# A gated scan with mixture of experts: chunk 0's transposed keys loaded from memory, and chunk 0's sums behind its scores and y

## What was changed

Chunk 0's `KS` is fetched from `kh_scratch` like the others, just ahead of chunk 1's; the four turns and ScalarE's copies are gone. On TensorE the sums of chunk 0 follow its y instead of preceding the scores of chunk 1, and the states for chunk 1 are turned behind the scores of chunk 2 (c = 1) instead of ahead of them. On VectorE all masks of chunk 1 come ahead of the first state update. The semaphores `ks_turned` and `ks_evac` are dropped.

```diff
@@ -371,6 +371,7 @@
             sp.wait_ge(s["kh_stored"], 16 * (NPC - 1))
             sp.wait_ge(s["kh_stored_last"], 16)
             sp.wait_ge(s["k_turned"], NG)
+            fetch_ks(0)
             fetch_ks(1)
             sp.wait_ge(s["ends_stored"], 16)
             fetch_decay(0)
@@ -666,13 +667,6 @@
                 k_piece(p)
 
 
-            act.wait_ge(s["kh_stored"], 16 * (NPC - 1))
-            act.wait_ge(s["k_turned"], NG)
-            for g in range(HG):
-                act.wait_ge(s["ks_turned"], g + 1)
-                act.activation(KS[:, 0, g * TG:(g + 1) * TG, :],
-                               bank[0][0:C, 0:TG * R].rearrange("p (n r) -> p n r", n=TG),
-                               ACT.Copy).then_inc(s["ks_evac"], 1)
             def rows_out(c, b):
 
                 act.wait_ge(s["y_turned"], B * c + b + 1)
@@ -1024,6 +1018,7 @@
                 if c < NC - 1:
                     if c == 0:
                         dve.wait_ge(s["kh_stored_last"], 16)
+                        masks(1)
                     for b in range(B):
                         own = slice(b * HM, (b + 1) * HM)
                         dve.wait_ge(s["sums_done"], B * c + b + 1)
@@ -1039,15 +1034,15 @@
                     for w, to in ((0, SA), (1, SJ)):
                         dve.tensor_tensor(to, SX, DC[0:HP, c % 2, :, w:w + 1].broadcast_to([HP, B * HM, 2, D]), ALU.mult)\
                            .then_inc(s["state_prod"], 1)
-                        if w == 0:
+                        if w == 0 and c >= 1:
                             masks(c + 1, [0])
                     dve.wait_ge(s["state_prod"], 2 * (c + 1))
                     if c >= 1:
                         dve.wait_ge(s["st_turned"], B * c)
                     dve.tensor_tensor(SN[:, :, 0], SA[:, :, 0], SJ[:, :, 1], ALU.add).then_inc(s["states_ready"], 1)
                     dve.tensor_tensor(SN[:, :, 1], SA[:, :, 1], SJ[:, :, 0], ALU.subtract).then_inc(s["states_ready"], 1)
-                    masks(c + 1, range(1, HG))
                     if c >= 1:
+                        masks(c + 1, range(1, HG))
                         scores_of(c - 1, [1])
                     dve.wait_ge(s["states_ready"], 2 * (c + 1))
 
@@ -1408,13 +1403,6 @@
             def group(c, g):
 
                 m = c * HG + g
-                if c == 0:
-                    if m >= 1:
-                        pe.wait_ge(s["ks_evac"], m)
-                    for j in range(TG):
-                        last = pe.transpose(bank[0][0:C, j * R:(j + 1) * R], KTc[:, g * TG + j, c, :],
-                                            ident[0:R, 0:R])
-                    last.then_inc(s["ks_turned"], 1)
                 if m == 2:
                     pe.wait_ge(s["safe_ready"], 1)
                 if m >= 3:
@@ -1453,33 +1441,41 @@
             pe.wait_ge(s["k_evac_late"], LATE)
             for g in range(HG):
                 group(0, g)
+            def chunk_sums(c):
+
+                pe.wait_ge(ks_loaded[c % 2], 16 * (c // 2 + 1))
+                for b in range(B):
+                    if c >= 1:
+                        pe.wait_ge(s["statex_ready"], B * (c - 1) + b + 1)
+                    for m in range(HM):
+                        for k in range(2):
+                            n = b * H + 2 * m + k
+                            last = pe.matmul(bank[3 + b][k * P // 2:k * P // 2 + DW, m * R:(m + 1) * R],
+                                             VVc[:, n, c, :], KS[:, c % 2, n, :], start=True, stop=True)
+                    last.then_inc(s["sums_done"], 1)
+
+            def turn_states(c):
+
+                pe.wait_ge(s["states_ready"], 2 * c)
+                for b in range(B):
+                    pe.wait_ge(s["y_evac"], B * (c - 1) + b + 1)
+                    for m in range(HM):
+                        last = pe.transpose(bank[5 + b][0:R, m * HP:(m + 1) * HP],
+                                            SN[:, b * HM + m].rearrange("p r d -> p (r d)"), ident[0:HP, 0:HP])
+                    last.then_inc(s["st_turned"], 1)
+
             for c in range(NC):
-                if c < NC - 1:
-                    if c == 0:
-                        pe.wait_ge(s["ks_evac"], HG)
-                    else:
-                        pe.wait_ge(ks_loaded[c % 2], 16 * ((c + 1) // 2))
-                    for b in range(B):
-                        if c >= 1:
-                            pe.wait_ge(s["statex_ready"], B * (c - 1) + b + 1)
-                        for m in range(HM):
-                            for k in range(2):
-                                n = b * H + 2 * m + k
-                                last = pe.matmul(bank[3 + b][k * P // 2:k * P // 2 + DW, m * R:(m + 1) * R],
-                                                 VVc[:, n, c, :], KS[:, c % 2, n, :], start=True, stop=True)
-                        last.then_inc(s["sums_done"], 1)
+                if 1 <= c < NC - 1:
+                    chunk_sums(c)
                 if c >= 1:
                     rows(c - 1, 0)
-                    pe.wait_ge(s["states_ready"], 2 * c)
-                    for b in range(B):
-                        pe.wait_ge(s["y_evac"], B * (c - 1) + b + 1)
-                        for m in range(HM):
-                            last = pe.transpose(bank[5 + b][0:R, m * HP:(m + 1) * HP],
-                                                SN[:, b * HM + m].rearrange("p r d -> p (r d)"), ident[0:HP, 0:HP])
-                        last.then_inc(s["st_turned"], 1)
+                if c >= 2:
+                    turn_states(c)
                 if c + 1 < NC:
                     for g in range(HG):
                         group(c + 1, g)
+                if c == 1:
+                    turn_states(c)
                 if c >= 1:
                     rows(c - 1, 1)
                 pe.wait_ge(s["sc_masked"], (c + 1) * HG)
@@ -1496,6 +1492,8 @@
                                 last = pe.matmul(y, ST[:, b, m, k * P // 2:k * P // 2 + DW], QTc[:, n, c, :],
                                                  start=False, stop=True)
                     last.then_inc(s["y_done"], 1)
+                if c == 0:
+                    chunk_sums(c)
             for b in range(B):
                 rows(NC - 1, b)
```

More of the change, by code:

```diff
@@ L271, in gated_scan_moe_glu_kernel @@
             ends_ready ends_stored min_ready min_turned safe_ready
-            kh_stored kh_stored_last ks_turned ks_evac sc_done sc_masked sums_done statex_ready state_prod states_ready st_turned st_evac
+            kh_stored kh_stored_last  sc_done sc_masked sums_done statex_ready state_prod states_ready st_turned st_evac
             y_done y_evac y_turned x_evac tile_scored
```

## The program it belongs to

```python
for t in range(S):
    ar, ai = (a_re_n[:, :, t, :, None], a_im_n[:, :, t, :, None])
    new_re = ar * S_re - ai * S_im
    new_im = ar * S_im + ai * S_re
    kv = np.einsum('bhd,bhe->bhde', k[:, :, t], v[:, :, t])
    S_re, S_im = (new_re + kv, new_im)
    y[:, :, t] = np.einsum('bhd,bhde->bhe', q[:, :, t], S_re)
...
x = _moe_ref(x=x, **moe_kwargs)
return _moe2_ref(x=x, **moe2_kwargs)
```

## The kernel as it stood

| what | value |
|---|---|
| TensorE busy, whole span | 510.7 us (82%) |
| VectorE busy | 387.6 us (62%) |
| ScalarE busy | 266.8 us (43%) |
| mean granted TensorE clock | 0.953 of full speed |
| keys, `kh_scratch` to `KS` (L369): size, issue, issue to landing | 576 KB, 0.32 us, 5.5 us |
| one mask of four heads (L1009) | 0.55 us |
| one of the two additions for the new state (L1047, L1048) | 0.56, 0.55 us |
| adding a chunk's sums to the state, two batches (L1034) | 1.15 us |
| gate scores of a tile (L1019) | 0.22 us |
| turning the states, in the chain (L1477) | 0.82 us |

### One profiled run, no edit

The page is one execution under the profiler, slowest core; times in us unless marked ns, Lnnn a source line. Parts: engine busy times, 40 slices in busy tenths (PEclk is TensorE's granted clock), DMA queues, the critical chain, the costliest instruction groups (busy, mean ns, idle before and its releaser), DMA issues.

```text
span 623.8 us, 9878 instructions
## 1 busy us (share of the span) xinstructions
PE 510.7 (82%) x3859; PEld 498.6 (80%) x3859; DVE 387.6 (62%) x672; ACT 266.8 (43%) x520; POOL 62.4 (10%) x77
## 2 busy tenths in 40 slices
PE   0039704177999952999999999999999999999998
PEld 0029604166999931999999999999999999999997
DVE  4999999997866653788878887445124313412321
ACT  4942226296233313765666676554025203502220
POOL 2000000001000004113731001401100010010000
PEclk9999997688999975899999999999999999999999
DMA  8990000114977146476898665501000000000001
GB/s 321 337 201 1 1 0 1 76 79 160 256 167 153 44 142 207 137 250 226 229 276 246 229 242 176 165 14 39 26 13 1 14 25 1 2 15 24 2 1 38
DMA packets 63278, 70.75 MB, mean 113 GB/s; under 512 B 34960, under 2 KB 52752, under 8 KB 62720
## 3 DMA queue, kind: packets, MB, share of 16 engines
q1 hardware_dynamic: 57248, 59.67, 33.0%
q0 software_dynamic: 2880, 7.30, 3.7%
q10 hardware_dynamic: 3104, 3.16, 1.4%
HBM read 55.89 MB, written 14.22 MB: 112 GB/s over the span
## 4 chain that ended last, share of the span: by engine, by line
PE 69%; DVE 7%; DMA 3%; issue 1%; ACT 0%; SPq 0%; DVEq 0%; POOL 0%; POOLq 0%
PE bank L1564 35%; PE bank L1650 12%; PE bank L1608 11%; PE bank L1423 3%; PE bank L1493 2%; DVE arena L953 2%; DMA arena<-x_scratch,src_i 2%; PE bank L1496 1%; PE bank L1449 1%; PE bank L1468 1%; PE bank L1573 1%; DVE arena L874 1%; DVE arena L948 1%; DMA arena<-decay_scratch 1%; DVE arena L873 1%
## 5 line engine op out<-in xcount | busy, mean ns | idle before, releaser
L1330 DVE TENSOR_TENSOR HF<-arena,bank 128x384 f32<-128x384 f32 x48 | 26.6, 553 | 91.1 <-PE bank L1564 86.7
L1564 PE MATMUL bank<-XNT,WG 128*128 128x384 f32 x432 | 82.9, 335 | 0.0
L1564 PE MATMUL bank<-XNT,WV 128*128 128x384 f32 x432 | 82.6, 334 | 0.0
L833 ACT ACTIVATE arena<-bank 128x384 f32<-128x384 f32 x48 | 23.6, 492 | 134.6 <-PE bank L1564 134.5
L1564 PEld LDWEIGHTS bank<-XNT,WV 128*128 128x128 f32 x432 | 75.6, 188 | 0.0
L1650 PE MATMUL bank<-WO,HT 128*128 128x384 f32 x432 | 75.5, 334 | 0.0
L1564 PEld LDWEIGHTS bank<-XNT,WG 128*128 128x128 f32 x432 | 75.4, 188 | 0.0
L1650 PEld LDWEIGHTS bank<-WO,HT 128*128 128x128 f32 x432 | 74.9, 188 | 0.0
L1564 PE MATMUL bank<-XDT,W 128*128 128x256 f32 x576 | 73.1, 289 | 1.6 <-DVE XDT L1204 1.3
L1564 PEld LDWEIGHTS bank<-XDT,W 128*128 128x128 f32 x576 | 72.5, 198 | 2.2 <-issue 2.2
L1354 PE MATMUL bank<-ident,arena 128*96 128x128 f32 x192 | 31.7, 342 | 46.1 <-DVE arena L937 39.0
(11 more groups left out here) (177 smaller groups left out, 791.0 us busy)
## 6 DMA issues: line engine op xcount, KB each, us to landing
S<-in_moe_w_dram SPq DMA_DIRECT2D x32, 768.0 KB, 7.0
kh_scratch<-arena SPq DMA_DIRECT2D x4, 1152.0 KB, 4.2
arena<-kh_scratch SPq DMA_DIRECT2D x6, 576.0 KB, 5.3
y_scratch<-arena ACTq DMA_DIRECT2D x16, 192.0 KB, 5.7
arena<-decay_scratch SPq DMA_DIRECT2D x14, 192.0 KB, 5.5
arena<-in_a_re_dram SPq DMA_DIRECT2D x4, 576.0 KB, 7.3
arena<-in_a_im_dram SPq DMA_DIRECT2D x4, 576.0 KB, 8.6
arena<-in_q_dram SPq DMA_DIRECT2D x4, 576.0 KB, 13.5
```

The costliest lines, as they stand in the source:

```text
L833: act.activation(SG[:, f % 2, :], bank[2 + f % 2][:, 0:TB], ACT.Silu)\
L1330: dve.tensor_tensor(HF[:, f % 2, :], SG[:, f % 2, :], bank[4 + f % 2][:, 0:TB], ALU.mult)\
L1564: last = pe.matmul(to, l, r, start=(n == 0), stop=(n == len(steps) - 1))
```

## Forecast, written ahead of the run

It took nearly always busy TensorE, with a chain of waits through the decay broadcast, as the bound. Saving 1.5 us would become a 2 to 3 us stall, shifting everything behind by 0.7 us: 624.9 us, range 622.8 to 627.2 us.

## Measured

Run time stayed within half a per cent, up by 0.39%.

The changed kernel took 626.94 us (median of 20 runs, 624.42 to 628.76) against 624.08 us before (20 runs, 622.77 to 627.73): ratio 1.0039, 95% interval 1.0024 to 1.0054, so slower by about 2.4 us (1.5 to 3.4 us).

What follows compares the result with a forecast made beforehand.

Steps and rivals of the forecast that it cites:

- no change that matters: Whole kernel: time within half a per cent of before, chance 0.86; faster 0.04, slower 0.10.
- its sum: TensorE around chunk 2: 1.5 us saved, stall of 2 to 3 us, everything behind 0.7 us later; 624.9 us.
- 1.5 us saved on TensorE: TensorE queue: four turns of chunk 0's keys taken away, about 0.35 us each, some 1.5 us freed.
- the pause: TensorE before chunk 2's last score group: idle from about 166.5 to 169.2 us, until VectorE's first mask of chunk 2.
- the keys came in time: Chunk 0's loaded keys, ahead of its sums: 5.5 us from issue to landing, in time.
- its strongest risk: Decay broadcast behind the added key transfer: landing 5.5 us later, at 166.1 us, products 2.9 us behind, kernel 627.8 us.

## Afterwards

### Why the forecast of "no change that matters" held, and where its sum was short

The prediction said 624.9 us, within half a per cent of before, because 1.5 us saved on TensorE would turn into a pause. Measured: 0.39% slower, 626.94 us. **The main cause of the loss is that the state chain of chunk 0 starts 2.3 us later (its products at 162.99 instead of 160.67 us), so the last score group of chunk 2 waits 1.86 us for the first mask of that chunk, and in the profiled execution the clock falls behind this wait.** The chunk loop got 1.94 us longer (72.20 us against 70.26 us). With the two things that hold up that chain put right together (the sums computed ahead of y, and the decay fetched ahead of the second key transfer), and everything else of the change kept, the pause all but went away, the loop took 69.80 us and the kernel 623.70 us, beside 623.75 us for the kernel before (ratio 1.0012, 0.9991 to 1.0032).

That the time lies in the forecast range of 622.8 to 627.2 us, 0.26 us below its upper end, is in part luck. The sum had the pause 0.8 us too long, and it left out two costs: the slow clock behind the pause (1.6 us) and the late counts (1.07 us).

- **The pause: right in its place, too long by 0.8 us.** The prediction followed sums, copies, products, additions and mask, and had TensorE idle from 166.5 to 169.2 us. It idled from 166.6 to 168.4 us, for the mask. That the order is enough to make it was shown without the added transfer: with the keys turned back and the new order kept, the pause was the same 1.86 us. That the place of the state turns matters was shown by putting them alone back ahead of the scores: one pause of 1.39 us at the turns, none at the mask, and a loop of 70.72 us.
- **The clock: missing from the sum.** It gave the work from the mask to the end of y 4.7 us (169.2 to 173.9 us), about what these steps took before at full clock; they took 6.57 us (168.45 to 175.02 us). In the stretch behind the pause the granted clock was 0.63, that is, most of it at the lower of the two levels (1.2 instead of 2.4 GHz); the state turns took 1.27 us instead of 0.82, the rows' turns 0.85 instead of 0.44, y 3.53 instead of 2.79: 0.45 + 0.41 + 0.74 = 1.6 us. With the pause filled by ten products that nobody reads the clock stayed at 1.00 and the loop took 70.86 us. So: about 1.7 us of turns saved (the first four score groups took 4.5 us with the turns, and eight without them 5.65 us), 1.86 us of pause and 1.6 us of slow clock lost: a loss of 1.8 us, close to the 1.94 us of the loop.
- **But the fall is not certain.** With the keys turned back a pause of the same 1.86 us left the clock at 1.00, and so did one of 1.39 us; behind pauses of 3.05 and 3.62 us it fell. The Trainium skill, "TensorE: Matmul & The Clock Gate", Part 1, says that a spell of idleness halves the clock and that the point of the change moves from run to run, as the chip's watching does not start with the kernel. The two pauses of 1.86 us, one with a fall and one without, agree with the second part; how long a spell has to be no run here shows. How many of the 20 runs of the change met the fall is not known. The mean granted clock of an execution is only a hint that it was common: it was 0.954 or less in all 20, and 0.956 or more in 31 of the 55 runs of the kernel before that were made beside the experiments. It does not tell where in an execution the clock was low.
- **The transfers: the keys came in time, the decay did not.** The prediction named the later decay as its strongest risk and left it out of the sum. One more key transfer of 576 KB ahead of it made the decay land 9.0 to 9.7 us behind the first key fetch in the three traces where it was the releaser, 6.5 us before. That is 2.5 to 3.2 us, less than the 5.5 us the prediction feared. In the changed kernel itself this cost nothing to be seen, since the sums were as late (products at 162.99 us, right behind the copy of the sums at 162.97 us). But it is the second gate: with the sums alone moved 1.5 us up in TensorE's order, VectorE waited 2.27 us for the decay (about 1 us of it because TensorE had begun the loop earlier in that trace) and the loop stayed at 72.25 us. The delay lies in the issuing: in that trace the second key transfer's issue took 0.75 us and that of the first decay broadcast 2.49 us instead of 0.78, while the last part, 5.31 us to the landing, was as before (5.35 us). The Trainium skill, "DMA: Bandwidth & Descriptors", section on queues, rings and completion order, has descriptors consumed in ring order on each DMA engine. No row here shows the decay waiting in a ring.
- **The late counts: not foreseen, cause open.** Behind the loop TensorE's product for the counts began 1.41 us behind its operand instead of 0.05 us, and 1.07 us of that went on to the issue of the later gather. All six traces in which chunk 0's keys come from memory have such a gap (0.68 to 1.41 us), the two with the keys turned by TensorE have none. Making the program as long as before, by 16 idle turns, left 0.68 us (they also made TensorE begin the loop 1.6 us earlier, so not only the length changed). The Trainium skill, "Runtime: NRT & Kernel Launch", Instruction fetch mechanics, says that a taken branch can force a fetch of code; there is a branch between the loop and the counts, in the kernel before too, but no run here shows that it is the reason.

The sum of loop and counts is 1.94 + 1.07 = 3.0 us, within the interval of the measured 2.4 us (1.5 to 3.4). The gather behind them took 6.3 to 9.6 us from trace to trace and blurs what arrives at the end. Summed in the same way, five of the six experiments lie within their intervals too; for the kernel with the sums alone moved the two parts give 2.0 + 0.5 = 2.5 us where the ratio says 0.8 us (-0.4 to 2.0), which is not explained.

### What to carry to other kernels

When work is moved out of the way of a later chain, follow every input of that chain to where it lands: here the sums and the decay broadcast were both needed, were delayed by the same change by about the same time, and moving the sums alone gained nothing in the loop. A pause on TensorE is to be priced at its length and, as an upper case, at what the work right behind it costs at the lower clock: here 1.86 us of waiting cost about 1.6 us more in one trace and nothing more in another. And one profiled execution is no verdict on a change of half a per cent: here the slower kernel had the shorter span, because of one gather.

### What the runs showed of the hardware

Behind a pause of 1.86 us in TensorE's work the granted clock was 0.63 over the next 4.6 us in one trace and 1.00 in another. One more 576 KB transfer ahead on the same queue made a small broadcast behind it land 2.5 to 3.2 us later; most of the difference was in the issuing (2.49 instead of 0.78 us for one broadcast), little of it between the issue and the landing (5.31 to 6.02 us instead of 5.35). The same gather took between 6.28 and 9.64 us.
